# Value products of windowed attention: the order of 64-key and 128-key products on TensorE

## The diff under test

In a step, the halves with the newer keys (array rows 0 to 63) and those with the older keys (rows 64 to 127) are no longer two separate runs. First the newer half of heads 0 to 3 (bank 3) takes turns with the older half of heads 4 to 7 (bank 4). After one semaphore the older half of heads 0 to 3 takes turns with the newer half of heads 4 to 7. The 128-key products, which took turns with the newer halves before, come together at the end. The products, their operands and their number are the same.

```diff
-        newer_half = sem("newer_half")
+        first_half = sem("first_half")
...
-                for g in range(H):
-                    if t != 2:
-                        part(g, 1, slice(0, P), A_CHUNK[t][1] // 2, True, True)
-                    last = part(g, 0, slice(0, WIN), (A_CHUNK[t][0] + 1) // 2, g % 4 == 0, False)
-                last.then_inc(newer_half, 1)
-                pe.wait_ge(newer_half, n + 1)
-                for g in range(H):
-                    last = part(g, 0, slice(WIN, P), (A_CHUNK[t][0] // 2) % NT, False, True)
+                newer, older = (slice(0, WIN), (A_CHUNK[t][0] + 1) // 2), (slice(WIN, P), (A_CHUNK[t][0] // 2) % NT)
+                for g in range(4):
+                    part(g, 0, *newer, g == 0, False)
+                    last = part(4 + g, 0, *older, g == 0, False)
+                last.then_inc(first_half, 1)
+                pe.wait_ge(first_half, n + 1)
+                for g in range(4):
+                    part(g, 0, *older, False, True)
+                    last = part(4 + g, 0, *newer, False, True)
+                if t != 2:
+                    for g in range(H):
+                        last = part(g, 1, slice(0, P), A_CHUNK[t][1] // 2, True, True)
                 last.then_inc(att_ready, 1)
```

## The program it belongs to

```python
def _attn_ref(q, k, v):                       # (4, 8, 576, 64) each
    scores = (1.0 / np.sqrt(D)) * np.matmul(q, k.transpose(0, 1, 3, 2))
    rel = pos[:, None] - pos[None, :]
    scores = np.where((rel >= 0) & (rel < 64), scores, -1000000000.0)
    scores = scores - np.max(scores, axis=-1, keepdims=True)
    attn = np.exp(scores)
    attn = attn / (np.sum(attn, axis=-1, keepdims=True) + 1e-09)
    return np.matmul(attn, v)

def _moe_ref(x, w_ch1, w_ch2):                # x: (4, 576, 512), hidden 2048
    mixed = np.real(np.fft.fft(np.fft.fft(x, axis=1), axis=2))
    u = x + mixed
    un = (u - mean(u)) / np.sqrt(var(u) + 1e-06)
    return u + np.maximum(un @ w_ch1, 0.0) @ w_ch2

def _moe2_ref(x, w_tok1, w_tok2, w_ch1, w_ch2):   # token hidden 256, hidden 1536
    u = x + (np.maximum(x.transpose(0, 2, 1) @ w_tok1, 0.0) @ w_tok2).transpose(0, 2, 1)
    return u + np.maximum(u @ w_ch1, 0.0) @ w_ch2
```

## Baseline

| what | value |
|---|---|
| median of 3 runs | 1065.1 us (1059.85 to 1071.42) |
| profiled execution | 1065.93 us, span 1063.8 us |
| TensorE matmul busy | 1032.5 us (97% of the span) |
| VectorE, ScalarE, GpSimd busy | 317.0, 227.6, 190.4 us |
| value products (L708) | 896 records, 115.4 us busy, 271 ns each |
| value products on the chain that ended last | 11% |
| mean granted clock of TensorE | 0.942 of full speed |
| first 320 us of the span | TensorE busy 296.1 us, VectorE 128.2, ScalarE 114.1 |
| all waits of TensorE listed from 20 to 290 us | 10.6 us |

### One profiled run, no edit

One profiled execution on the slowest core, in us unless ns is written; L12 is line 12 of the kernel. 1 busy time (PEld: TensorE's weight loads), 2 busy tenths in 40 slices (PEclk: granted clock), 3 DMA queues, 4 the chain that ended last, 5 costly groups with the idle time before them and its releaser, 6 DMA issues.

```text
span 1063.8 us, 15302 instructions
## 1 busy us (share of the span) xinstructions
PE 1032.5 (97%) x6064; PEld 910.7 (86%) x6064; DVE 317.0 (30%) x556; ACT 227.6 (21%) x528; POOL 190.4 (18%) x220
## 2 busy tenths in 40 slices
PE   4999999999999999999999999999999999999997
PEld 3777888887899999999999999987899998999996
DVE  1344344445323222222222222245222212221211
ACT  3343345333211111111111111121111111111110
POOL 0413043313797100000000007900000000000000
PEclk9676779677999999999999999999999999999999
DMA  9443431115501100101001034468201010101000
GB/s 219 106 91 84 101 95 56 40 31 168 189 1 46 60 1 22 38 0 59 0 0 60 1 103 126 139 208 260 76 1 60 1 59 0 59 1 60 1 30 30
DMA packets 96393, 71.24 MB, mean 67 GB/s; under 512 B 58896, under 2 KB 73936, under 8 KB 96340
## 3 DMA queue, kind: packets, MB, share of 16 engines
q1 hardware_dynamic: 95700, 68.39, 22.5%
q0 software_dynamic: 640, 2.10, 0.5%
HBM read 51.59 MB, written 18.88 MB: 66 GB/s over the span
## 4 chain that ended last, share of the span: by engine, by line
PE 93%; DMA 2%; DVE 1%; issue 1%; ACT 1%; SPq 1%; DVEq 0%; ACTq 0%
PE ps L638 25%; PE ps L640 24%; PE ps L639 24%; PE ps L708 11%; PE ps L694 3%; PE ps L658 3%; PE ps L682 2%; PE ps L810 1%; DMA yd<-x_out 1%; DMA u_out<-yd 1%; DMA ubE<-u_out 1%; DVE yd L1336 0%; DMA mask<-in_mask 0%; DVE xdl L922 0%; SPq L442 0%
## 5 line engine op out<-in xcount | busy, mean ns | idle before, releaser
L638 PE MATMUL ps<-unh,w1h 128*128 128x384 f32 x672 | 229.2, 341 | 0.1
L1297 DVE SCALAR_TENSOR_TENSOR hl<-ps,hh 128x384 fp32r<-128x384 f32 x168 | 93.7, 558 | 452.4 <-ACT hh L1055 452.4
L640 PE MATMUL ps<-unh,w1l 128*128 128x384 f32 x672 | 226.7, 337 | 0.0
L639 PE MATMUL ps<-unl,w1h 128*128 128x384 f32 x672 | 225.8, 336 | 0.0
L640 PE MATMUL ps<-w2h,hl 128*128 128x512 f32 x504 | 199.4, 396 | 0.0
L639 PE MATMUL ps<-w2l,hh 128*128 128x512 f32 x504 | 199.1, 395 | 0.0
L1055 ACT ACTIVATE hh<-ps 128x384 fp32r<-128x384 f32 x168 | 82.6, 492 | 538.8 <-PE ps L640 538.8
L638 PE MATMUL ps<-w2h,hh 128*128 128x512 f32 x504 | 196.1, 389 | 0.0
L638 PEld LDWEIGHTS ps<-unh,w1h 128*128 128x128 f32 x672 | 126.5, 188 | 6.2 <-DVE unl L1237 0.6
L639 PEld LDWEIGHTS ps<-unl,w1h 128*128 128x128 f32 x672 | 126.4, 188 | 5.3
L640 PEld LDWEIGHTS ps<-unh,w1l 128*128 128x128 f32 x672 | 126.1, 188 | 0.0
(11 more groups left out here) (116 smaller groups left out, 946.5 us busy)
## 6 DMA issues: line engine op xcount, KB each, us to landing
w_raw<-in_moe_w_ch SPq DMA_DIRECT2D x28, 256.0 KB, 4.3
xt<-x_out SPq DMA_DIRECT2D x20, 256.0 KB, 3.6
ub<-u_mid SPq DMA_DIRECT2D x6, 768.0 KB, 4.6
x_out<-ub SPq DMA_DIRECT2D x6, 768.0 KB, 3.6
q_in<-in_q SPq DMA_DIRECT2D x16, 256.0 KB, 3.5
k_in<-in_k SPq DMA_DIRECT2D x16, 256.0 KB, 4.6
v_in<-in_v SPq DMA_DIRECT2D x16, 256.0 KB, 4.3
w_raw<-in_moe_w_ch SPq DMA_DIRECT2D x4, 1024.0 KB, 6.5
```

What stands on the lines that cost most here:

```text
L638: mm(out_, lhs[0], rhs[0], start=first, stop=False)
L639: mm(out_, lhs[0], rhs[1], start=False, stop=False)
L640: return mm(out_, lhs[1], rhs[0], start=False, stop=last)
L1297: nc.vector.scalar_tensor_tensor(hl_[:, j % 2, :], ps[:, j % 4, 0:BLK], 0.0, hh_[:, j % 2, :].bitcast(F32), ALU.max, ALU.subtract)\
```

## Forecast, written ahead of the run

TensorE was taken to bound the kernel where the change acts. Sixteen full steps give 34 to 57 us, four 65-query steps 0 to 5, less about 8 for waits: 42 us less, 1023 us, between 1006 and 1041.

## On the chip

The edit saved 8.4% of the run time.

The kernel takes 975.73 us (974.69 to 983.59, 4 runs) against 1067.93 us before in the same measurement (1059.85 to 1071.42, 4 runs). The ratio is 0.916, with a 95% interval of 0.909 to 0.924. That is 92 us less, where 42 us less was forecast.

What follows compares the result with a forecast made beforehand.

Steps and rivals of the forecast that it cites:

- The direct part: Value steps before the first MLP: uniform shapes and overlapping halves make a full-clock step 1.8 to 3.0 us shorter than 5.4.
- the factor for the clock: Value steps at lower granted clock take about 1.19 times as long, so the saving becomes 2.1 to 3.6 us a step.
- The share taken off for new waits: Shorter value steps expose ScalarE's copies and exponentials and the query-copy wait more often; about 8 us taken off.
- The strongest way to the other side: Value products in alternating row halves still switch at 0.13 us, clock falls further; about 1068 us; no separate chance given.

Runs made afterwards that it cites:

- slow stretch cut in two: Kernel before, reordered: 128-key products alternate with newer halves of heads 0 to 3, older halves of 4 to 7 follow; semaphore; then roles exchanged. 1050.47 us, ratio 0.985.
- slow stretch, then crosswise: Kernel before, reordered: 128-key products alternate with newer halves of heads 0 to 3, older of 4 to 7; semaphore; other halves crosswise. 1049.08 us, ratio 0.983.

## Review

### Why the prediction was wrong: the direct gain was right, the clock was taken as fixed

The prediction said 1023 us (1006 to 1041), 42 us less; the kernel took 975.7 us, 92 us less. The direction was right, and the forecast was under half of the gain that came.

**The main cause of the measured gain is that 128-row and 64-row products no longer take turns.** With only the 128-key products moved behind the halves, and the halves in their old order, the kernel took 997.4 us against 1065.3 us before: 68 us of the 92. With the 128-key products cut to 64 rows (which leaves out half the keys of one block) and the old order kept, 32 alternating records took 0.94 to 1.10 us instead of 4.13 us. A change of shape costs 0.13 us: in the old order a full step at full clock has 17 of them (15 between its products, one on entering it and one on leaving) and takes 5.39 us, with the 128-key products at the end it has 2 and takes 3.37 us, and 2.02 us / 15 = 0.135 us; with crosswise halves the pair is 4.38 and 2.46 us, and 1.92 us / 15 = 0.128 us. The Trainium skill, TensorEngine Tiling (Array Packing), section Tiling Modes, says that changing the tiling mode drains the engine, while changing only the tile does not; these runs agree in what it costs, with 0.13 us a change of mode and 32 records in 0.94 us where only the column half changes; the drain itself is in no row.

The other part of the change is the crosswise order of the halves. Alone, with a 128-key product still before each pair, it took the kernel to 1013.6 us, 52 us less. The 68 and the 52 us do not add up to 92, because either one alone removes most of the falls of the clock. Counted from the changed kernel, putting the alternation back costs 38 us (1013.6) and putting the old order of the halves back costs 22 us (997.4).

**The direct part was sized well, at the upper end of its range.** The prediction expected a full step (128 queries, 48 records) at full clock to become 1.8 to 3.0 us shorter; it became 2.93 us shorter (5.39 to 2.46), by about 1.97 us for the shape changes and 0.96 us for the crosswise halves. The 65-query step became 0.92 us shorter (2.37 to 1.45), crosswise order alone. Sixteen of one and four of the other are 50.6 us, where the middle of the prediction had about 41. Halves in different array rows and different banks do overlap: 32 records of the 65-query tile take 1.45 us, against 2.37 us when the eight newer halves come first and the eight older ones after. The Trainium skill, TensorEngine Tiling (Array Packing), section Restrictions and Gotchas, has different row tiles write different banks, as this order does.

**The step that failed was the factor for the clock.** The prediction took 1.19 as the ratio of the mean step to the full-clock step, applied it to the saving, and left every other row as it was. So it had the new steps run at the same lowered clock as the old ones, and the rows around them gain nothing. But the fall of the clock was itself mostly a consequence of the slow steps. (The ratio was a little low too: it was read from steps of 6.2 to 6.6 us, but three steps took 8.62 us, wholly at half speed, and 115.4 us less four times 2.37 is a mean of 6.6 us, 1.23 times 5.39.) The busy times account for the whole: TensorE's busy time fell by 96.0 us; 50.6 of them are the shorter steps at full clock, 20.2 are value products that no longer run at half clock (70.8 us less on that line in all), and 25.2 are the rows around them, such as the transposes of the probabilities, whose mean length went from 380 to 286 ns. Idle time grew by 5.5 us, and 96.0 - 5.5 is the 90.5 us between the two profiled spans. So the clock is worth about 40 to 45 us, nearly as much as the direct part, and the prediction had about 7 us of it. Of the 50 us by which the forecast fell short, the clock is by far the largest part; the direct part, taken at the middle of its range, is about 10.

How much of each order is the clock's is seen by adding to 975.7 us what its steps at full clock cost more than those after the change, and comparing. The slow stretch is the one in which a 128-key product takes turns with one 64-key half, 32 records in 4.13 us; "cut in two" has it as twice 16 records with eight quick ones between; "crosswise" is the pairing of halves in different rows and banks:

| order of the value products | changes in a step | full step at full clock, us | sum at full clock, us | measured, us | left for the clock, us | mean clock |
|---|---|---|---|---|---|---|
| before | 17 | 5.39 | 1026 | 1067.9 | 42 | 0.942 |
| slow stretch cut in two | 17 | 5.03 | 1019 | 1050.5 | 32 | 0.963 |
| slow stretch, then crosswise | 17 | 4.93 | 1016 | 1049.1 | 33 | 0.966 |
| crosswise, 128-key products between | 17 | 4.38 | 1006 | 1013.6 | 7 | 0.992 |
| 128-key products at the end only | 2 | 3.37 | 994 | 997.4 | 3 | 0.994 |
| after, value step done twice | 4 | 5.02 | 1023 | 1020.7 | -2 | 0.996 |
| after | 2 | 2.46 | 976 | 975.7 | 0 | 0.998 |

The clock's share does not follow the time in value products: 5.02 us with 96 records cost no clock, 5.03 us with 48 records cost 32 us. Nor does it follow the number of changes (17 in the four upper rows) or take one unbroken slow stretch (uncut 33 us, cut in two 32 us). What the three orders with a large share have in common, and the others have not, is what TensorE did before the clock fell: 32 records of a step in the slow stretch, 8 to 10 in a microsecond. The crosswise order with the same 17 changes has its 48 records in 4.38 us, and no fall from 60 to 200 us. That these slow stretches bring the clock down is thus what is left when the time in value products, the number of changes and the unbroken length are taken out; they do not do so every time, and the exact rule is not shown.

The few microseconds in the lower rows are of another kind. The four lower orders, the changed one too, have a fall behind the last value step, among the Fourier products, next to a wait of 1.8 to 2.8 us for VectorE: in the changed kernel the clock is 0.66 from 170 to 175 us, and the wait of 2.8 us ends at 170.35 us. The kernel with 128-key products cut to 64 rows had a fast pace and still took 13 us more than its steps explain (one run): the same fall, next to a wait of 3.1 us, lasted from about 176 to 200 us in it, and from the last value step to the first MLP product it took 7.5 us more than the changed kernel; its start at half speed lasted longer too. Why one such fall lasts under 4 us and another 24 stays open.

**The share taken off for new waits was about right.** The prediction took off 8 us because ScalarE and the copies would show more often; idle time on TensorE grew by 5.5 us. But it grew in another place: the waits for the query copy went only from 4.7 to 4.9 us, while those for VectorE's combination of the Fourier sums went from 1.3 to 4.2 us, with one of 2.8 us. That the sum came near is luck in part. The strongest way to the other side, halves in alternating rows that cost 0.13 us each, did not come: 16 records of them took 0.48 to 0.69 us at full clock in the chain of the changed kernel, 0.03 to 0.04 us each.

### What to carry to other kernels

Order small products so that all of one array shape (rows by columns of the stationary operand) come together, and pair those in different row halves and different banks; a change between 128 and 64 rows costs 0.13 us here, about as much as a whole product (two records, 0.07 us each) of a run without crosswise pairs. Before summing a gain on TensorE, look at the granted clock around the slow stretch: if it falls there, the fall is part of what the change removes, and the untouched rows behind it have to be in the sum at full clock.

### What the runs showed that was not expected

In the kernel before, the clock fell while the profile showed TensorE fully busy: four windows of 1 us with busy shares of 1.00 but only 8 to 10 records each, the clock at 0.71 in the last of them and then at 0.50. The Trainium skill, TensorE: Matmul & The Clock Gate, Part 1, has the gate follow how busy the engine has been; here the profile's busy share, which counts records that overlap, did not tell that, and the records of a window did better.

The granted clock of a trace is not to be trusted for the first stretch. In the kernel with the slow stretch uncut and the other halves crosswise (1049.1 us) it reads 1.00 from 20 to 60 us, but its timeline has

```profile
45.69 1.99 PE L682 MATMUL ps<-kT,qR 64*64 64x128 f32 x32
47.60 7.77 PE L708 MATMUL ps<-v_in,pT 128*64 128x65 f32 x48
```

where the same scores take 1.11 us and the same step 4.93 us later on. Scores of 32 records make a good ruler: 1.11 us at full speed, 1.99 us at half. All profiled kernels begin at half speed by it (1.98 or 1.99 us for the first scores), so that the mean clocks in the table are upper bounds. They are not even high by the same amount: the trace of the kernel before shows the half speed from 30 to 40 us as 0.50, that of the changed kernel shows 1.00 for its own. The column of what is left for the clock, which rests on times, does not have this fault.
